# Chunk attention scores by head: 64 rows of q against 72 columns of keys, two heads in alternation into two banks

**Profiler page.** How to read it: one execution, slowest core, us unless ns; L and a number is a source line. 1 busy time by engine, 2 the same in 40 slices (tenths; PEclk the granted TensorE clock), 3 DMA queues, 4 the chain that set the end, 5 groups by cost and what they waited for, 6 DMA issues and landing times.

```text
span 1640.3 us, 23531 instructions
## 1 busy us (share of the span) xinstructions
PE 1631.5 (99%) x9070; PEld 1369.9 (84%) x9070; DVE 1005.9 (61%) x1343; ACT 828.5 (51%) x1276; POOL 360.9 (22%) x383
## 2 busy tenths in 40 slices
PE   9999999999999999999999999999999999999998
PEld 7777777777777777778888888889989988998898
DVE  6665555555556544345443496679667956885684
ACT  5444344443443433335446744765576557556743
POOL 5333456566656643210000000000000000000000
PEclk9999999999999999999999999999999999999999
DMA  7563778778787772356815575566557565756563
GB/s 173 146 160 105 237 229 255 220 234 261 234 244 225 212 224 60 92 177 218 276 43 194 198 260 201 206 241 217 202 201 258 186 218 199 263 193 212 201 215 131
DMA packets 248142, 329.04 MB, mean 201 GB/s; under 512 B 80864, under 2 KB 193504, under 8 KB 233952
## 3 DMA queue, kind: packets, MB, share of 16 engines
q1 hardware_dynamic: 248032, 327.54, 62.2%
HBM read 233.83 MB, written 93.65 MB: 200 GB/s over the span
## 4 chain that ended last, share of the span: by engine, by line
PE 96%; DVE 1%; DMA 1%; SPq 1%; ACT 1%; issue 0%; POOL 0%; ACTq 0%; DVEq 0%; POOLq 0%
PE ps_y L1580 21%; PE ps_h L1538 20%; PE ps_y L1630 12%; PE ps_y L1672 8%; PE ps_a L1672 8%; PE ps_a L1630 7%; PE ps_h L1630 5%; PE ps_h L1672 3%; PE ps_a L1496 2%; PE ps_a L1678 2%; PE ps_y L1678 2%; PE ps_a L1512 2%; PE ps_a L1525 2%; PE ps_h L1678 1%; PE ps_y L1428 0%; DMA w_out_ops<-stage 0%
## 5 line engine op out<-in xcount | busy, mean ns | idle before, releaser
L1538 PE MATMUL ps_h<-xc,w_hi 128*128 128x512 f32 x1008 | 320.3, 399 | 0.0
L1580 PE MATMUL ps_y<-g_hl,w_hi 128*128 128x512 f32 x896 | 286.1, 401 | 0.4 <-DVE g_hl L1189 0.4
L1183 DVE TENSOR_TENSOR sq_f<-act_f 128x512 f32<-128x512 f32 x112 | 87.8, 784 | 254.9 <-ACT act_f L907 254.9
L1538 PEld LDWEIGHTS ps_h<-xc,w_hi 128*128 128x128 f32 x1008 | 183.3, 188 | 46.7 <-issue 12.3
L1580 PEld LDWEIGHTS ps_y<-g_hl,w_hi 128*128 128x128 f32 x896 | 162.2, 188 | 42.7 <-issue 13.1
L1538 PE MATMUL ps_h<-xc,w_lo 128*128 128x512 f32 x504 | 197.3, 391 | 0.0
L1630 PE MATMUL ps_y<-w_hi,xc 128*128 128x512 f32 x560 | 182.3, 389 | 0.0
L907 ACT ACTIVATE act_f<-ps_h 128x512 f32<-128x512 f32 x112 | 66.8, 597 | 221.8 <-PE ps_h L1538 220.9
L1580 PE MATMUL ps_y<-g_hl,w_lo 128*128 128x512 f32 x448 | 175.5, 392 | 0.0
L758 POOL TENSOR_TENSOR kv_raw<-kv_raw 72x512 f32<-72x512 f32 x112 | 139.4, 1245 | 4.4
L1672 PE MATMUL ps_a<-xc,ring 128*128 128x256 f32 x1152 | 137.8, 280 | 0.0
(11 more groups left out here) (164 smaller groups left out, 2748.9 us busy)
## 6 DMA issues: line engine op xcount, KB each, us to landing
xc<-w_out_ops SPq DMA_DIRECT2D x70, 1024.0 KB, 5.1
xc<-w_in_ops SPq DMA_DIRECT2D x40, 1536.0 KB, 6.8
attn_out_hl<-xo_hl SPq DMA_DIRECT2D x44, 288.0 KB, 2.5
xc<-attn_out_hl SPq DMA_DIRECT2D x24, 512.0 KB, 5.0
xc<-w_in_ops SPq DMA_DIRECT2D x40, 256.0 KB, 7.0
stage<-in_moe_w_in SPq DMA_DIRECT2D x32, 256.0 KB, 3.8
stage<-in_moe_w_out SPq DMA_DIRECT2D x32, 256.0 KB, 5.1
stage<-in_moe_w_in SPq DMA_DIRECT2D x64, 128.0 KB, 2.9
```

The source lines that it names most:

```text
L1183: nc.vector.tensor_tensor(sq_f[:, f % 2, :], act_f[:, f % 2, :], act_f[:, f % 2, :], ALU.mult).then_inc(square_done, 1)
L1538: mm = nc.tensor.matmul(ps_h[:, f % 2, :], left[:, f, kd * P:(kd + 1) * P], xc[:, buf, right, kd, :], start=(kd == 0 and n == 0), stop=(kd ...
L1580: mm = nc.tensor.matmul(ps_y[:, m, :], left, right, start=(f == 0 and n == 0), stop=(f == NF - 1 and n == 2))
```

**Old kernel.**

- time, median of 3: 1642.77 us (1641.97 to 1644.81)
- profiled execution: own time: 1642.45 us
- its span: 1640.3 us
- TensorE matmul busy: 1631.5 us (99%)
- TensorE weight load busy: 1369.9 us (84%)
- VectorE / ScalarE / GpSimd busy: 1005.9 / 828.5 / 360.9 us
- TensorE's share of the chain that ended last: 96%, of it the score matmuls of the chunks 2%
- granted TensorE clock: 0.999

**Computes.**

```python
k_p = k.reshape(B, H, Sp, 8, D).mean(axis=3)          # Sp = 72 pooled keys
v_p = v.reshape(B, H, Sp, 8, D).mean(axis=3)
scores = matmul(q, k_p.transpose(0, 1, 3, 2)) / sqrt(D)
attn = softmax(scores)                                # with 1e-9 added to the sum
x = matmul(attn, v_p)                                 # -> [4608, 512]
h = maximum(x @ w_in, 0);  x = (h * h) @ w_out        # first MLP, 512 -> 2048 -> 512
h = x @ w_in2;             g = clip_ramp(h)           # 0, h, or (h + 1)**2 / 4 between
out = g @ w_out2
```

**Modification.** The scores of a unit are computed head by head. Each of the three matmuls becomes two: the 64 rows of one head's q against the 72 columns of that head's keys. The head alternates from matmul to matmul; head 0 reads partitions 0 to 63 and writes bank 0 of `ps_a`, head 1 reads partitions 64 to 127 and writes bank 1. The order of the rows of `stat` and of the blocks of `probs` becomes head, then query block; VectorE reads the scores from the two banks, and the turning of the probabilities picks its blocks by the new order. The attention of the first batch is left as it is.

```diff
                     dve.wait_ge(scores_ready, b.times(NU, u + 1))
-                    scores = groups(bank_b[0:QT, 0:GRP * SP_])
-                    nc.vector.tensor_reduce(stat[:, u % 2, 0, :], scores, AX_X, ALU.max).then_inc(max_done, 1)
+                    scores = ps_a[0:QT, :, 0:NJ * SP_].rearrange("p a (j n) -> p a j n", j=NJ)
+                    nc.vector.tensor_reduce(stat[:, u % 2, 0, :].rearrange("p (a j) -> p a j", a=2), scores,
+                                            AX_X, ALU.max).then_inc(max_done, 1)
                     dve.wait_ge(max_done, b.times(NU, u + 1))
-                    nc.vector.tensor_tensor(groups(probs[:, u % 2, :]), scores, row_stat(u % 2, 0),
+                    top = stat[:, u % 2, 0, :].rearrange("p (a j) -> p a j", a=2).unsqueeze(3).to_broadcast([QT, 2, NJ, SP_])
+                    nc.vector.tensor_tensor(probs[:, u % 2, :].rearrange("p (a j n) -> p a j n", a=2, j=NJ), scores, top,
                                             ALU.subtract).then_inc(shifted, 1)
...
                     for j in range(NJ):
-                        mm = nc.tensor.matmul(bank_b[0:QT, j * 2 * SP_:(j + 1) * 2 * SP_],
-                                              q_t[:, j * QT:(j + 1) * QT], k_bd[:], start=True, stop=True)
+                        for a in range(2):
+                            head = slice(a * D, (a + 1) * D)
+                            mm = nc.tensor.matmul(ps_a[0:QT, a, j * SP_:(j + 1) * SP_], q_t[head, j * QT:(j + 1) * QT],
+                                                  k_bd[head, a * SP_:(a + 1) * SP_], start=True, stop=True)
                     mm.then_inc(scores_ready, 1)
...
                             mm = nc.tensor.transpose(ps_a[0:SP_, a, j * QT:(j + 1) * QT],
-                                                     probs[:, w % 2, (2 * j + a) * SP_:(2 * j + a + 1) * SP_],
+                                                     probs[:, w % 2, (a * NJ + j) * SP_:(a * NJ + j + 1) * SP_],
                                                      ident[0:QT, 0:QT])
```

**Forecast.** The prediction took TensorE to bound the kernel; twelve overlapping records plus the switch cost 0.55 to 0.73 us against 0.64, taken as 0.02 us gained per unit, 1.2 us in all: 1641.5 us, range 1632 to 1653.

**After the run.** The edit hardly moved the run time (+0.31%).

The changed kernel takes 1648.16 us (median of 8 runs, 1647.39 to 1650.14) against 1642.77 us: ratio 1.0031, 95% interval 1.002 to 1.0042, so 5.4 us slower. The profiled execution took 1648.57 us with a span of 1646.5 us, 6.2 us more than the span before.

The account below looks back on a forecast made before the run.

Parts of the forecast that it names:

- the price of the new burst: Twelve score records plus the switch of shape on TensorE: 0.55 to 0.73 us per burst, against 0.64 before.
- TensorE bounds the kernel: Whole kernel: TensorE's matmuls are busy 99% of the span and hold 96% of the chain of waits.
- a burst's gain or loss passes to the end 56 times: Score bursts: what one gains or loses on TensorE reaches the end of the kernel, once in each of 56 units.
- VectorE's reading has slack: VectorE's two readings of the scores keep their element count and have slack before the probabilities are turned a slot later.
- the two heads would run side by side: Score matmuls: two heads overlap in the two halves of the array's rows, the only source of gain; serial streaming stays 0.64 us.
- the product with v shows the same kind of price for a change of shape: Product with v: 0.72 us beyond the usual pace, 0.43 explained by four records of 288 columns, 0.29 left for switching.
- The strongest way to end slower: Score bursts: heads sharing output columns don't overlap, about 0.27 us of switching added per unit, 15 us in all, 1658 us.
- The pace of the old burst: Six score records before the change: TensorE held for 0.64 us, or 107 ns per 144 columns.
- The price of the switch: Changing the matmul shape around each score burst: 0.18 to 0.29 us, with the product with v as evidence.
- The pace of the new records: Twelve score records of 72 columns: 0.35 to 0.44 us, from first-batch bursts at 46 and 37 ns per record.
- the 0.02 us gained per unit: Net gain taken for each score burst of a unit, 1.2 us in all over 56 units.

**Why the prediction was wrong.**

It forecast 1641.5 us, 1.2 us gained and no change the likeliest by a little (slower by over 0.2% had a chance of 0.31); measured were 1648.16 us, 5.4 us lost.

The main cause: the split by rows costs about 340 ns of TensorE per burst, for entering and leaving the 64-row shape, and six pairs of short records side by side take only 223 ns less than the six long records that they replace (513 against 736 ns). Doubling the bursts showed it: six more pairs add 513 ns to each burst where six long records add 736, so the changed form was 6.7 us faster with doubled bursts (1675.23 against 1681.97 us) and 5.4 us slower with single ones. With 128 rows and everything else of the change kept, the gap in front of the burst was as before the change and the one behind shrank from 175 to 51 ns; without the overlap that kernel took 1657.89 us.

The step that failed is the price of the new burst. The prediction added 0.35 to 0.44 us for twelve records and 0.18 to 0.29 us for the switch of shape, and took 0.62 us, 0.02 under its price of the old burst; the new burst holds TensorE for 0.853 us. Both terms were too small, by about as much. The old burst was priced too low as well, which hid 0.095 of these 0.233 us: that the measured time lies within the stated range of 1632 to 1653 us owes something to this luck.

**What held.** That TensorE bounds the kernel, that a burst's gain or loss passes to the end 56 times, that VectorE's reading has slack (TensorE's waits for all other engines came to 4.0 us, after 3.9), that the two heads would run side by side, and that the product with v shows the same kind of price for a change of shape. The strongest way to end slower, heads that don't overlap, did not happen.

**The pace of the old burst, mis-sized too, in the other direction.** It was read as 107 ns per 144 columns, the 0.64 us from the first score record to the start of the next MLP matmul, divided by six. That start is recorded 28 ns behind the last score record, while that record still streams; the rest appears as a longer step to the MLP matmul after it, 324 ns instead of 231. The records themselves start 122 ns apart, and the old burst held TensorE for 0.735 us, not 0.64. By itself this error spoke against the change; but the same reading of the tail went into the price of the switch.

**The price of the switch, mis-sized.** The prediction put 0.18 to 0.29 us; it is 0.34. Of it some 87 ns lie in front of the burst (318 ns behind the MLP matmul instead of 231), 55 in the first pair, whose weights are loaded with nothing running, and about 200 behind the last pair. The prediction took its upper end from the product with v, whose two heads run side by side by output columns, as what its records do not explain; the lower end has no working. The trace of before held the number: where the product stands alone between MLP matmuls, it goes 1291 ns from the last MLP matmul in front to the second one behind, so it holds TensorE for 1291 - 2 x 231 = 829 ns, and its four records of 288 columns, two at a time at the true pace of 244 ns, explain 488 of them. That leaves 341.

**The pace of the new records, mis-sized.** Twelve records were put at 0.35 to 0.44 us; the six pairs take 0.51, at 85 ns. The figure came from bursts of the first batch whose weights are 64 wide. These are 96 wide, and with weights 72 wide in the changed kernel (a quarter of the scores left out) the pairs stood 65 ns apart and the time was 1643.75 us. So a matmul cut to 72 columns no longer hides 96 columns of weights: with 128 rows and no overlap, twelve such records hold TensorE for 1.05 us where the six long ones took 0.735. That the weights set the pace in this 128-row form too is inferred from the same 85 ns; it was not run with narrower weights.

The lower ends, 0.35 and 0.18, add up to 0.53 us and not to the 0.55 of the prediction, and the middle of 0.55 to 0.73 is 0.64, no gain at all, so the 0.02 us gained per unit had no working either. With the three numbers as measured the sum would have been 0.51 + 0.34 = 0.85 against 0.735 us, 6.6 us lost.

The Trainium skill, "TensorEngine Tiling (Array Packing)", section "Key Properties", says that changing the tiling mode, and not just the tile, drains TensorE. The traces agree: the queue of weight loads idles 0.35 us for no visible engine ahead of a burst with 64 rows, 19.1 us in all, and 0.5 us in all with 128 rows. What inside the engine takes the 340 ns was not taken apart further.

**What to carry to other kernels.**

Splitting TensorE's rows between two heads pays a price once per burst and gains per pair: here 340 ns against 37 ns for each pair of 72 columns, so the break-even is at about nine pairs in a row, an estimate from these numbers. Before cutting a matmul, compare its streaming time with the time its weights need: what falls below the weights' time is not gained (here 72 columns would stream in 61 ns by the pace of the long records, and weights 96 wide held them at 85). And price a burst from the last steady matmul in front of it to the first steady one behind it, for the start of the next matmul alone hides the tail.

**What the runs showed of the hardware.**

- Two 64-row matmuls into different banks started 7 ns apart, and the next pair followed after 85 ns, as long as one 128-row matmul of the same columns took by itself: the overlap is complete, for these sizes. (The recorded lengths, 245 and 248 ns, say less, since the profile models the ends of matmuls.)
- A 72-column float32 record took 85 ns with weights 96 wide and 128 rows, a pair of them with 64 rows took the same 85, and a pair with weights 72 wide took 65. In the 64-row bursts the two heads' weight loads overlapped too: they start 6 or 7 ns apart in nearly every pair, and twelve loads took no longer than six steps.
- In these runs weights were loaded ahead, under the matmul in front, only where the shape stayed: the load for the old burst began with the preceding MLP matmul (3 ns behind its start, with 128 rows in the changed kernel too), that for the new one 0.31 us behind its start.
- A burst that changes shape cost about 340 ns beyond the time of its matmuls, split by rows (the scores, 340) or by output columns (the product with v, 341); both figures are differences worked out from the starts of matmuls.
